# Late results of eight token tiles are gathered and combined while the last expert of the first layer runs

### What is the reference?

```python
def _moe_ref(x, w_gate, w_noise, noise, w1, w2):
    ...
    top2 = np.argpartition(-noisy_logits, 2, axis=1)[:, :2]
    ...
            h = np.maximum(x[mask] @ w1[e], 0.0)
            out[mask] += top2_w[mask, k, None] * (h @ w2[e])

def _moe2_ref(x, w_gate, w1, w2, capacity):
    logits = x @ w_gate
    expert_idx = np.argmax(logits, axis=1)
    ...
            disp[e, counts[e]] = x[i]      # while the expert has room
    ...
    h = np.maximum(np.einsum('ecd,edf->ecf', disp, w1), 0.0)
    y = np.einsum('ecf,efd->ecd', h, w2)
    ...
            out[i] = gate_w[i] * y[expert_idx[i], pos[i]]
```

### Which lines change?

GpSimd reads from the token counts (`reach`) how many tiles of slots must be stored before the late results of token tiles 0 to 3, and of 4 to 7, are complete. It gathers each group when they are, ScalarE scales them (after the early ones, before its next weight pieces) and GpSimd adds them. Token tiles 8 to 11 stay as before, but VectorE's combines are placed between its low parts of earlier tiles. GpSimd's gathers of early results, and its scatters of both layers, alternate with low parts of weights, three transfers to a piece. The hidden tile is split and waited for in halves of 512 columns. The output rows' index is added up by GpSimd in the place of VectorE. Odd tiles are transposed into another pair of PSUM banks.

```diff
+GROUPS = 2
+EARLY = GROUPS * NT // 3
...
-            dve.tensor_tensor(lo, bank(t % 2, DM), hi.bitcast(F32), ALU.subtract).then_inc(z.x_low, 1)
+            dve.tensor_tensor(lo, bank(3 * (t % 2), DM), hi.bitcast(F32), ALU.subtract).then_inc(z.x_low, 1)
...
+                link(dve.tensor_tensor(upto, rank[:, NT // 3:NT:NT // 3, E - 1:E].to_broadcast([P, GROUPS, NT]),
+                                       tile_rows[:, :].unsqueeze(1).to_broadcast([P, GROUPS, NT]), ALU.is_gt))
+                link(dve.tensor_reduce(last_of, upto, AX, ALU.add))
+                dve.tensor_scalar(reach[:, :], last_of, starts[:, E - 1:E], None, ALU.add).then_inc(reach_ready, 1)
...
-                dve.tensor_tensor(dest[:, bass.ds(t, 1)], of_tile(extra[:, :, 0:1], t), empty_dest[:, bass.ds(t, 1)],
-                                  ALU.max).then_inc(z.y_copied, 1)
...
             def split_hidden(t):
-                dve.wait_ge(z.h_turned, t + 1)
-                dve.tensor_copy(split_h[:, 0, :], bank(4, F)).then_inc(z.h_split, 1)
-                dve.wait_ge(z.h_split, 2 * t + 1)
-                dve.tensor_tensor(split_h[:, 1, :], bank(4, F), split_h[:, 0, :].bitcast(F32),
-                                  ALU.subtract).then_inc(z.h_split, 1)
+                for half in range(2):
+                    cols = slice(half * 512, (half + 1) * 512)
+                    dve.wait_ge(z.h_turned, 2 * t + half + 1)
+                    dve.tensor_copy(split_h[:, 0, cols], bank(4 + half, 512)).then_inc(z.h_split, 1)
+                    dve.wait_ge(z.h_split, 4 * t + 2 * half + 3)
+                    dve.tensor_tensor(split_h[:, 1, cols], bank(4 + half, 512), split_h[:, 0, cols].bitcast(F32),
+                                      ALU.subtract).then_inc(z.h_split, 1)
...
                     low_parts(1, 0, 0, 0, PIECES // 2)
+                    gp.wait_ge(reach_ready, 1)
...
-                    for t in range(NT):
-                        gather_results(gp, 0, t, x_tiles[:, t, :]).then_inc(gathered[t], 16)
-                    low_parts(1, 0, 0, PIECES // 2, PIECES)
+                    for p in range(PIECES // 2, PIECES):
+                        for t in range(3 * p - 3 * PIECES // 2, 3 * p - 3 * PIECES // 2 + 3):
+                            gather_results(gp, 0, t, x_tiles[:, t, :]).then_inc(gathered[t], 16)
+                        low_parts(1, 0, 0, p, p + 1)
+                    for g in range(GROUPS):
+                        group = range(g * NT // 3, (g + 1) * NT // 3)
+                        stored = gp.value_load(reach[0:1, g:g + 1], min_val=0, max_val=TILES)
+                        gp.wait_ge(st[0].y_stored, 16 * stored + 16)
+                        gp.sem_inc(passed, 1)
+                        for t in group:
+                            need(gp, combined, t - AHEAD + 1)
+                            gather_results(gp, 1, t, x_first[:, t % AHEAD, :]).then_inc(gathered_late[t], 16)
+                        for t in group:
+                            gp.wait_ge(scaled_late, t + 1)
+                            gp.tensor_tensor(x_tiles[:, t, :], x_first[:, t % AHEAD, :], x_tiles[:, t, :], ALU.add
+                                             ).then_inc(combined, 1)
                     low_parts(1, 1, 1, 0, PIECES // 2)
                     gp.wait_ge(st[0].all_stored, 1)
-                    for t in range(NT):
+                    for t in range(EARLY, NT):
                         need(gp, combined, t - AHEAD + 1)
                         gather_results(gp, 1, t, x_first[:, t % AHEAD, :]).then_inc(gathered_late[t], 16)
...
-                if s == 1:
-                    low_parts(1, 1, 1, PIECES // 2, PIECES)
-                    gp.wait_ge(own_stored, 16)
-                    for t in range(FIRSTS[s]):
...
+                if s == 0:
+                    low_parts(0, 0, 0, PIECES // 2, PIECES)
+                    gp.wait_ge(z.slots_ready, 1)
+                    for p in range(PIECES):
+                        low_parts(0, 1, 1, p, p + 1)
+                        for n in range(3 * p, 3 * p + 3):
+                            scatter(n // 2, n % 2)
+                else:
+                    gp.wait_ge(z.slots_ready, 1)
+                    for p in range(4):
+                        if p == 2:
+                            gp.wait_ge(own_stored, 16)
+                            for t in range(FIRSTS[s]):
+                                gp.indirect_dma_start(out=extra[:, t, :], out_offset=None, in_=own_rows[:, :],
+                                                      in_offset=bass.IndirectOffsetOnAxis(pick_i[:, t:t + 1], 0)
+                                                      ).then_inc(own_landed[t], 16)
+                        for t in range(3 * p, 3 * p + 3):
+                            scatter(t, 0)
+                        low_parts(1, 1, 1, PIECES // 2 + p, PIECES // 2 + p + 1)
...
-                    gp.wait_ge(st[1].y_copied, 2 * t + 2)
+                    gp.wait_ge(st[1].y_copied, t + 1)
+                    gp.sem_inc(passed, 1)
+                    gp.tensor_tensor(dest[:, t:t + 1], extra[:, t, 0:1].bitcast(I32), empty_dest[:, t:t + 1], ALU.add).then_inc(dest_ready, 1)
+                    gp.wait_ge(dest_ready, t + 1)
...
                     high_parts(1, 0, 0, (1, 1), free=let_go(st[0], upto))
-                    high_parts(1, 1, 1, (1, 2), free=let_go(st[0], whole), end=PIECES // 2)
                     act.wait_ge(gates_ready, 1)
...
+                    for t in range(EARLY):
+                        act.wait_ge(gathered_late[t], 16)
+                        act.activation(x_first[:, t % AHEAD, :], x_first[:, t % AHEAD, :], ACT.Copy,
+                                       scale=gates[:, 1, t:t + 1]).then_inc(scaled_late, 1)
+                    high_parts(1, 1, 1, (1, 2), free=let_go(st[0], whole), end=PIECES // 2)
...
-                    for t in range(NT):
-                        dve.wait_ge(scaled_early, t + 1)
+                    def combine(t):
+                        dve.wait_ge(combined, t)
                         dve.wait_ge(gathered_late[t], 16)
...
+                    for t in range(NT):
+                        if t >= NT - 2 * (NT - EARLY) + 2 and t < NT - 2:
+                            combine(t + 2)
+                        low_turned(dve, z, t)
...
-                        mm = pe.transpose(bank(t % 2, DM)[:, b * P:(b + 1) * P],
+                        mm = pe.transpose(bank(3 * (t % 2), DM)[:, b * P:(b + 1) * P],
...
                 def down(t, e):
-                    pe.wait_ge(z.h_split, 2 * t + 2)
+                    def hidden(half):
+                        pe.wait_ge(z.h_split, 4 * t + 2 * half + 4)
```

More of the change, by code:

```diff
@@ L162, in build @@
         gates = sb("gates", [P, 2, NT])
-        empty_dest = sb("empty_dest", [P, SPARE])
+        empty_dest = sb("empty_dest", [P, SPARE], I32)
         meta = sb("meta", [P, TILES + E + 2], I32)
+        reach = sb("reach", [P, GROUPS], I32)
         slot_i = sb("slot_i", [P, 2, NT], I32)
@@ L245, in build @@
         gates_ready = sem("gates_ready")
+        reach_ready = sem("reach_ready")
         scaled_early = sem("scaled_early")
+        scaled_late = sem("scaled_late")
         combined = sem("combined")
@@ L254, in build @@
         kept_free = sem("kept_free")
+        dest_ready = sem("dest_ready")
         class Stage:
@@ L460, in route @@
                 link(dve.reciprocal(x_gate, best),
-                     dve.tensor_copy(x_dest, token[:, :]))
+                     dve.tensor_tensor(x_dest.bitcast(I32), token[:, :], moved, ALU.subtract))
                 dve.sem_inc(z.slots_ready, 1)
@@ L474, in route @@
             if s == 0:
+                upto = temp(3).rearrange("p t e -> p (t e)")[:, 0:GROUPS * NT].rearrange("p (g k) -> p g k", g=GROUPS)
+                last_of = bank(7, 512)[:, 416:416 + GROUPS]
+                link(dve.tensor_tensor(upto, rank[:, NT // 3:NT:NT // 3, E - 1:E].to_broadcast([P, GROUPS, NT]),
+                                       tile_rows[:, :].unsqueeze(1).to_broadcast([P, GROUPS, NT]), ALU.is_gt))
+                link(dve.tensor_reduce(last_of, upto, AX, ALU.add))
+                dve.tensor_scalar(reach[:, :], last_of, starts[:, E - 1:E], None, ALU.add).then_inc(reach_ready, 1)
                 dve.wait_ge(z.exp_out, 3)
@@ L826, in _ @@
                                           ).then_inc(z.first_landed[t], 16)
-                if s == 1:
-                    low_parts(1, 1, 1, PIECES // 2, PIECES)
-                    gp.wait_ge(own_stored, 16)
-                    for t in range(FIRSTS[s]):
-                        gp.indirect_dma_start(out=extra[:, t, :], out_offset=None, in_=own_rows[:, :],
-                                              in_offset=bass.IndirectOffsetOnAxis(pick_i[:, t:t + 1], 0)
-                                              ).then_inc(own_landed[t], 16)
@@ L834, in _, with scatter @@
-                if s == 0:
-                    low_parts(s, 0, 0, PIECES // 2, PIECES)
```

(28 more changed lines are left out.)

### Where does the old version spend its time?

How to read it: one execution, slowest core, us unless ns; L and a number is a source line. 1 busy time by engine, 2 the same in 40 slices (tenths; PEclk the granted TensorE clock), 3 DMA queues, 4 the chain that set the end, 5 groups by cost and what they waited for, 6 DMA issues and landing times.

```text
span 984.9 us, 16538 instructions
## 1 busy us (share of the span) xinstructions
PE 862.1 (88%) x4655; PEld 715.4 (73%) x4656; DVE 546.3 (55%) x910; ACT 368.0 (37%) x622; POOL 554.7 (56%) x360
## 2 busy tenths in 40 slices
PE   4899999999963977999999999997853879999993
PEld 4688889888853756878878787875732758888872
DVE  5888888888855513444444444442346364545532
ACT  3878787787843302211112202010422113442200
POOL 7665757575408975643335515147341757996480
PEclk8999999999995987999999999998977879999996
DMA  7645253526975754543335525246372656775330
GB/s 162 160 111 144 62 148 100 151 58 204 419 278 188 228 220 145 174 161 128 128 128 154 176 75 162 87 137 211 117 225 88 154 163 194 228 246 177 123 144 32
DMA packets 78209, 157.36 MB, mean 160 GB/s; under 512 B 27876, under 2 KB 28644, under 8 KB 75494
## 3 DMA queue, kind: packets, MB, share of 16 engines
q1 hardware_dynamic: 44742, 67.86, 22.6%
q10 hardware_dynamic: 26624, 67.12, 21.8%
q0 software_dynamic: 6816, 22.04, 6.6%
HBM read 107.66 MB, written 49.33 MB: 159 GB/s over the span
## 4 chain that ended last, share of the span: by engine, by line
PE 58%; issue 15%; POOL 11%; DVE 5%; DMA 5%; ACT 2%; another core or an unknown queue 1%; SPq 1%; ACTq 0%; POOLq 0%; DVEq 0%
PE banks L1432 10%; PE banks L1434 10%; PE banks L1433 10%; POOL arena L789 8%; PE banks L1267 5%; PE banks L1285 4%; PE banks L1286 3%; PE banks L1258 3%; PE banks L1259 3%; DMA tokens_and_shared<-rows_by_slot 2%; PE banks L1235 2%; PE banks L1447 2%; PE banks L1297 2%; PE banks L1423 1%
## 5 line engine op out<-in xcount | busy, mean ns | idle before, releaser
L789 POOL TENSOR_TENSOR arena<-raw_ring,arena 128x1024 fp32r<-128x1024 f32 x128 | 302.3, 2397 | 228.9 <-ACT arena L959 228.5
L959 ACT ACTIVATE arena<-raw_ring 128x1024 fp32r<-128x1024 f32 x128 | 133.3, 1058 | 465.8 <-PE banks L1434 245.8
L1432 PE MATMUL banks<-arena,split_h 128*128 x352 | 144.7, 411 | 15.4 <-DVE split_h L537 9.5
L1432 PE MATMUL banks<-arena,split_x 128*128 x352 | 144.4, 410 | 6.6 <-DVE split_x L504 6.6
L1434 PE MATMUL banks<-arena,split_h 128*128 x352 | 140.6, 399 | 5.1 <-issue 5.1
L1433 PE MATMUL banks<-arena,split_h 128*128 x352 | 140.2, 398 | 3.9 <-issue 3.8
L1433 PE MATMUL banks<-arena,split_x 128*128 x352 | 140.7, 400 | 0.0
L1434 PE MATMUL banks<-arena,split_x 128*128 x352 | 140.6, 399 | 0.0
L510 DVE TENSOR_SCALAR tokens_and_shared<-banks 128x512 f32<-128x512 f32 x88 | 60.6, 690 | 135.1 <-PE banks L1434 96.4
L1109 DVE TENSOR_TENSOR arena<-banks,arena 128x384 fp32r<-128x384 f32 x192 | 99.0, 542 | 20.5 <-ACT arena L887 20.5
L1103 DVE TENSOR_REDUCE top<-banks 128x1 f32<-128x768 f32 x96 | 91.1, 949 | 19.8 <-PE banks L1259 19.2
(11 more groups left out here) (201 smaller groups left out, 1387.9 us busy)
## 6 DMA issues: line engine op xcount, KB each, us to landing
raw_ring<-in_moe_w ACTq DMA_DIRECT2D x128, 512.0 KB, 3.7
tokens_and_shared<-rows_by_slot SPq DMA_DIRECT2D x37, 256.0 KB, 3.5
rows_by_slot<-arena SPq DMA_DIRECT2D x8, 1024.0 KB
raw_ring<-in_q SPq DMA_DIRECT2D x40, 192.0 KB, 3.6
raw_ring<-in_k SPq DMA_DIRECT2D x40, 192.0 KB, 4.0
results_by_slot<-tokens_and_shared SPq DMA_DIRECT2D x29, 256.0 KB
rows_by_slot<-arena SPq DMA_DIRECT2D x5, 1028.0 KB
results_by_slot<-arena SPq DMA_DIRECT2D x5, 1024.0 KB
```

The source lines that it names most:

```text
L789: gp.tensor_tensor(arena[:, lo:lo + PIECE], ring[:, slot * PIECE:(slot + 1) * PIECE], arena[:, hi:hi + PIECE].bitcast(F32), ALU.subtract). ...
L959: act.activation(arena[:, hi:hi + PIECE], ring[:, slot * PIECE:(slot + 1) * PIECE], ACT.Copy).then_inc(w_high, 1)
L1432: pe.matmul(out_ap, left[:, 0, tile], hi, start=(b == 0), stop=False)
```

### How long did it take before?

| | us |
|---|---|
| median of 3 runs | 992.1 (984.87 to 992.62) |
| the profiled execution's own time | 987.0 |
| its span | 984.9 |
| TensorE busy in the span | 862.1 (88%) |
| VectorE busy | 546.3 (55%) |
| ScalarE busy | 368.0 (37%) |
| GpSimd busy | 554.7 (56%) |

### What happened to the run time?

The edit saved 4.9% of the run time.

| | before | after |
|---|---|---|
| median of 10 runs, us | 988.47 (984.87 to 992.62) | 940.18 (936.98 to 943.87) |
| the profiled execution's own time, us | 987.0 | 945.8 |
| its span, us | 984.9 | 944.0 |

The ratio of after to before is 0.951 (95% interval 0.9485 to 0.9535): 48 us faster, by medians. The profiled execution of after is one of its longer ones, so the two traces differ by 40.9 us only.

The account below looks back on a forecast made before the run. At the seam between the expert layers, TensorE was taken as bound by what reaches it. Seam 4 + early gathers 3 + scatters and halves 1 - addition 1 = 7 us gained, for 985 us, between 972 and 997.

Parts of the forecast that it names:

- The step that failed: Scatters alternated with low parts of weights, and the hidden split done in halves: together worth 0 to 2 us.
- The early gathers: Beside expert 7: spreading the first twelve gathers between pieces shortens VectorE's waits of 5.91 and 7.80 us, by 3 us.
- The addition at the end: End of the kernel: GpSimd's small addition for the output rows' index costs under 1 us.
- The seam between the layers: Between the expert layers: eight of twelve late gathers leave, up to 10 us; the router ends 4 us sooner.
- The way to slower: Eight gathers beside expert 7's last tiles bring 13.7 us of waits again, seam gains nothing: 1003 us; slower's chance 0.17.

### Why was the prediction wrong?

**The outcome.** 985 us was forecast (972 to 997), 7 us less than the 992.1 us then on record, with 38% for faster by over 1%; measured were 940.18 us against 988.47, ratio 0.951 (0.9485 to 0.9535). The direction was right; the gain was 48 us, 7 times the forecast.

**The main cause of the gain.** Two parts that the forecast took for small bring most of it: the runs of indirect transfers on GpSimd are broken up by low parts of weights, three transfers to a piece, and the output rows' index moves from VectorE to GpSimd. With these alone (alternating scatters of both layers, index on GpSimd) the kernel before fell from 985.37 to 950.98 us, 34.4 us. The alternating scatters alone gave 17.7 us (989.67 to 972.02). Another 8 us, in the traces, come from the early gathers, which are broken up in the same way.

**Why the runs cost.** In the kernel before, GpSimd issued 24 scatters 1.27 us apart. From about the twelfth on TensorE's matmuls, in the middle of a product and waiting for nothing that the profile names, came more than 1 us apart: 9 in 12 us, where undisturbed stretches have 55 in 11 us. VectorE waited 11.70 and 12.03 us for TensorE: the last matmuls of the two halves of a product stand at 351.49 and 354.21 us, but TensorE's semaphore updates for them came at 364.22 and 376.94 us, where 0.41 us from start to update is usual. ScalarE's wait of 37.49 us ended with the second of these updates; some 15 us of it are there without a stall. VectorE's and GpSimd's own operations ran at their usual speed. So the run holds up TensorE, and the others through it. A kernel with the order of before, and only an addition and its wait ahead of every transfer, which puts them 1.50 us apart, took 969.66 us in place of 989.67, and TensorE was busy throughout the 24 scatters. At 1.38 us, without a wait, half the stall came back: six tiles' worth of work took 87.1, 79.5 and 72.4 us at 1.27, 1.38 and 1.50 us. Since low parts of weights came no sooner there, missing weights aren't the reason. Nor is the traffic as such: the DMA engines were busy 0.44 of the time in the stall, and 0.68 in the changed kernel, where three scatters alternate with a piece of 2.4 us and TensorE is busy for 46 of 46 us.

**The step that failed.** The prediction said that the alternating scatters and the split halves are worth 0 to 2 us, "as the sum of GpSimd's work before the last scatter stays nearly the same". The sum did stay, but it was the wrong measure: what counts is what the run of transfers does to TensorE. The term was put at 0 to 2 us; the alternating scatters alone measured 17.7 us, and in the traces the first layer's gave 18.9 us. The profile of before showed it: its slices had TensorE busy 7 tenths from 345 to 394 us beside slices of 9, and that stretch was left out of the sum, because the change was thought to act at the seam. The halves of the hidden split weren't tried by themselves.

**The early gathers.** Two waits of VectorE beside expert 7, the last of the first layer (5.91 and 7.80 us, "remote") were rightly read as a mark of the twelve gathers in a row, and rightly expected to shrink, but put at 3 us. The two tiles there went from 33.7 to 25.7 us, 8.0 us; with the gathers in their old place and only set 1.50 us apart they took 26.1 us. It was the same stall as at the scatters, and the step that was missed was to ask where else transfers stand in a run.

**The index.** The addition at the end was put at a cost of under 1 us. It was a gain: with the index put back on VectorE the changed kernel took 959.89 us, 18 us more by the ratios. There are two reasons. Between output scatters the addition sets them 1.49 us apart in place of 1.27, so the end of the kernel went from 33.3 to 25.4 us. And on VectorE the operation, 0.16 us by itself, lasted 9.15 us (6.08 us in the kernel before), until GpSimd's unbroken run of low parts ended, and held up the split that TensorE waited 7.56 us for. The Trainium skill, in "SBUF — State Buffer", section "SBUF: two separate sides", says that a VectorE operation with two inputs in SBUF and a GpSimd operation that reads SBUF share a port pair as an exclusive lock. The trace agrees where the operation took 2.20 us and ended with the GpSimd instruction of 2.4 us that was under way. In the costly cases it doesn't fit the end of one instruction: the wait lasted through three or four of them, to the end of the run. What tells the two cases apart wasn't tried. This also fits with why alternation alone gave nothing in the second layer (190.6 us for fifteen tiles, 189.5 before): the time went into a longer wait of this operation, 9.13 us; with the index moved as well the tiles took 182.2 us.

**The seam between the layers.** Here the forecast was near: 4 us of gain, for the reason that only part of the eight tiles' work can be used. Measured were 5.3 us in the traces; with the late results put back in the seam the changed kernel took 946.79 us, 3.6 us more by the ratios (0.9546 and 0.951), whose intervals overlap. The reason was only half right. GpSimd's four pieces do stand ahead of the last gathers, but the wait that decides is earlier: TensorE turns two token tiles right behind the last product and then waits 9.78 us, because ScalarE copies them only after four high parts of weights.

**The way to slower.** It was to be the eight gathers beside expert 7 that bring VectorE's waits again. They went in two groups of four, and no such wait is in the trace.

**What stays open.** Tiles 6 to 27 of the first layer took 265.7 us before and 271.1 after, and between 263.6 and 270.4 us in the six other kernels; no part of the change was tied to it. What TensorE shares with a fast run of indirect transfers was not found. Whether the distance or the wait for the addition does the rest between 1.38 and 1.50 us isn't settled either. Nor is it settled that the stall is there when nothing is recorded: each execution, the timed ones too, comes with a span and a granted clock from a recording, and the recording is itself short in this stretch. Of the 384 semaphore updates that the 24 scatters make (16 each), the trace holds 76 at 1.27 us, 116 at 1.38, 162 at 1.50, and 279 in the changed kernel. Instruction fetch is an unlikely reason: between 343 and 377 us the trace has a single packet of 16 KB on an instruction queue, while TensorE's matmuls trickled for 20 us. The Trainium skill, in "Runtime: NRT & Kernel Launch", section "Instruction fetch mechanics", says that instructions come in 16 KiB blocks over a DMA queue of the engine's own; if that is so, one late block would give one gap, not a row of them.

### What carries over to other kernels?

Look at a long run of indirect transfers on GpSimd as a cost to TensorE and to all that wait for it, even where nothing waits for the transfers: break it up with GpSimd's other work, or set the transfers some 0.2 us further apart, and check the matmuls inside it for gaps that the profile puts down to "issue". Keep small VectorE operations with two operands in SBUF away from long unbroken GpSimd work, if TensorE waits behind them. Before a forecast, ask of each reordered operation where else it stands in the trace, and read those stretches too.

### What did the runs show of the hardware?

- Indirect transfers of 128 rows of 2 KB, 1.27 us apart, cost next to nothing for some eight transfers (the first layer's scatters). Then TensorE's reports came 12.3 and 22.3 us late, and from the twelfth transfer its matmuls came down to 9 in 12 us. At 1.38 us apart, without a wait between them, part of that stayed; at 1.50 us, with a wait for an addition, none, over 24 transfers.
- The granted clock follows: TensorE fell to 0.50 of full speed, the lower of its two levels (1.2 of 2.4 GHz), in the stall, and its matmuls went from 0.39 to 0.59 us.
- A VectorE operation on one element per partition, with both inputs in SBUF, took 0.16 us alone and 9.15 us beside a run of five GpSimd subtractions, ending with the last of them; beside another run it took 2.20 us and ended with the subtraction under way.
